# Attention hash as four full-height products behind a value product, with the output turned two blocks later

### What does this kernel compute?

```python
q_bits = (np.einsum('bhsd,dk->bhsk', q, proj) > 0).astype(np.int64)
k_bits = (np.einsum('bhsd,dk->bhsk', k, proj) > 0).astype(np.int64)
powers = 2 ** np.arange(n_bits)
mask = np.sum(q_bits * powers, axis=-1)[:, :, :, None] == np.sum(k_bits * powers, axis=-1)[:, :, None, :]
scores = np.where(mask, scale * np.matmul(q, k.transpose(0, 1, 3, 2)), -1000000000.0)
attn = np.exp(scores - np.max(scores, axis=-1, keepdims=True))
attn = attn / (np.sum(attn, axis=-1, keepdims=True) + 1e-09)
return np.matmul(attn, v)          # q, k, v: (2, 8, 768, 64), proj: (64, 6)
```

### Which lines change?

Queries and keys of a head are also laid out on the host as one 128 x 768 array (queries on partitions 0 to 63, keys on 64 to 127) and loaded by a DMA of their own into the part of `x_sb` that is written last. The hash becomes four products of 128 rows x 32 columns of weights (block diagonal, `pair_w`), each over 192 columns, into bank 7; they are issued at the end of p = 2, behind the second half of the value product, instead of eight products of 64 x 32 in p = 4. The bits are taken at the start of p = 3 on VectorE (128 x 192 instead of 128 x 384) and placed by eight DMAs instead of four, one head earlier. The output is turned in p = 5 instead of p = 3, into bank 7. The first head keeps its hash in p = 4, and the last head its turning in p = 3.

```diff
+            def load_pair(n):
+                sp.dma_start(pair_qk, hash_dram[bass.ds(n, 1), :, :].rearrange("a p s -> p (a s)")).then_inc(pair_in, DMA)
...
+            def place_bits(n, r, m):
                 sp.wait_ge(bits_scaled, n)
+                sp.wait_ge(scores_ready, m * TILES + TILES)
                 for j in range(NQ):
+                    for w, stack in enumerate((stack_a2, stack_b2)):
+                        at = j * QUAD + w * (QUAD // 2)
+                        sp.dma_start(stack[r][D:D + QUAD // 2, j * QT:(j + 1) * QT].bitcast(F32),
+                                     bits[at:at + QUAD // 2, 0:QT].bitcast(F32)).then_inc(bits_in[r], DMA)
...
             def body(m, r, k):
+                if within(m, 2) and (not isinstance(m, int) or m > 0):
+                    pool.wait_ge(k_low, m + 2)
+                    pool.wait_ge(k_again, m + 2)
+                    scale_bits(m + 2, QT, pair_times)
...
+            def pair_hashes():
+                for j in range(NQ):
+                    last = nc.tensor.matmul(pair_ps[j * QUAD:(j + 1) * QUAD, :], pair_w, pair_qk[:, j * QT:(j + 1) * QT],
+                                            start=True, stop=True)
+                last.then_inc(hash_ready, 1)
...
-                    transpose_probs(m, p, hashes_can_run)
+                    transpose_probs(m, p)
...
                     if p == 2 and within(m, -1):
                         times_v(m - 1, 1 - r, 1)
-                    if p == HALF and within(m, -1):
-                        transpose_o(m - 1)
-                    if hashing:
-                        hashes(both)
+                    if p == (TILES - 2 if first_head(m) else 2) and within(m, 2):
+                        pe.wait_ge(hash_taken, m + 2)
+                        pe.wait_ge(pair_in, (m + 1) * DMA)
+                        pair_hashes()
+                    if p == turn_at(m) and within(m, -1):
+                        if within(m, 2):
+                            pe.wait_ge(hash_taken, m + 3)
+                        if isinstance(m, int) and m == HEADS - 1:
+                            pe.wait_ge(x_scaled, m - 1)
+                        transpose_o(m - 1, turned_ps)
...
+            def take_pair_hashes():
+                nc.vector.tensor_scalar(bits[:, 0:QT], pair_ps, 0.0, pair_less, ALU.is_gt, ALU.subtract)\
+                    .then_inc(hash_taken, 1)
...
                 for p in range(TILES):
+                    if p == HALF and within(m, 2) and not first_head(m):
+                        next_bits(m, r, k)
                     if p + 2 < TILES or within(m, 1):
                         mins(*target(m, r, k, p))
...
-                    if p == HALF and within(m, -1):
-                        scale_o(m - 1, 1 - r, k + r - 1)
-                    if p == TILES - 2 and within(m, 2):
-                        dve.wait_ge(hash_ready, m + 3)
-                        dve.wait_ge(bits_in[1 - r], (k + 1) * NQ * DMA)
-                        take_hashes()
+                    if p == turn_at(m) and within(m, -1):
+                        scale_o(m - 1, 1 - r, k + r - 1, turned_ps)
```

More of the change, by code:

```diff
@@ L34, with kernel_program @@
 DMA = 16
-def kernel_program(nc, qk, v, consts, phi, w1, w2, w_in, w_out, out):
+def kernel_program(nc, qk, v, hash_in, late, consts, phi, w1, w2, w_in, w_out, out):
     B, H, _, _, S = qk.shape
@@ L64, in kernel_program @@
     v_dram = v.rearrange("b h p n -> (b h) p n")
+    hash_dram = hash_in.rearrange("b h p s -> (b h) p s")
     with ExitStack() as ctx:
@@ L88, in kernel_program @@
         proj_w = const[:, P + SL:P + SL + QUAD]
-        q_scale, k_scale, bit_less, bit_times = [const[:, P + SL + QUAD + c:P + SL + QUAD + c + 1] for c in range(4)]
-        pair_sum = const[:, P + SL + QUAD + 4:P + SL + QUAD + 4 + 2 * SL]
+        q_scale, k_scale, bit_less, bit_times, pair_less, pair_times = [
+            const[:, P + SL + QUAD + c:P + SL + QUAD + c + 1] for c in range(6)]
+        pair_w = const[:, P + SL + QUAD + 6:P + SL + QUAD + 6 + QUAD]
         ones = sb("ones", [P, P])
@@ L127, in kernel_program @@
         x_flat = x_sb[:, :, :, :].rearrange("p n t f -> p (n t f)")
+        pair_qk = x_sb[:, PAIRS - 1, :, :].rearrange("p t f -> p (t f)")
         SLOTS = 12
@@ L162, in kernel_program @@
         phi_sb = small[:, 0:CH * SL].rearrange("p (c s) -> p c s", c=CH)
+        pair_sum = small[:, HC // 2:HC // 2 + 2 * SL]
         d_high = small[:, 0:SL]
@@ L189, in kernel_program @@
         hash_ps = ps[:, 6:8, 0:HC // 2]
+        QT = S // NQ
+        pair_ps = ps[:, 7, 0:QT]
+        turned_ps = ps[:, 7, 0:HC]
         ones_set = sem("ones_set")
@@ L211, in kernel_program @@
         late_bits = sem("late_bits")
+        pair_in = sem("pair_in")
         bits_in = [sem(f"bits_in{r}") for r in range(2)]
@@ L304, in place, with first_head, turn_at, placed @@
             return HALF * r + p if p < HALF else HALF + p
+        def first_head(m):
+            return isinstance(m, int) and m == 0
+        def turn_at(m):
+            return HALF if isinstance(m, int) and m == HEADS - 1 else TILES - 1
+        def placed(r, k):
+            return k * 2 * NQ * DMA + (NQ if r else 2 * NQ) * DMA
         def target(m, r, k, p):
@@ L441, in load_v, with place_first_bits @@
                              v_dram[bass.ds(n, 1), :, :].rearrange("a p n -> p (a n)")).then_inc(v_in[r], DMA)
-            def place_bits(n, r):
+            def load_pair(n):
+                sp.dma_start(pair_qk, hash_dram[bass.ds(n, 1), :, :].rearrange("a p s -> p (a s)")).then_inc(pair_in, DMA)
+            def place_first_bits():
+                sp.wait_ge(bits_scaled, 1)
+                for j in range(NQ):
+                    sp.dma_start((stack_a2, stack_b2)[j % 2][1][D:D + QUAD, (j // 2) * HC:(j // 2 + 1) * HC].bitcast(F32),
+                                 bits[j * QUAD:(j + 1) * QUAD, :].bitcast(F32)).then_inc(bits_in[1], DMA)
+            def place_bits(n, r, m):
                 sp.wait_ge(bits_scaled, n)
+                sp.wait_ge(scores_ready, m * TILES + TILES)
                 for j in range(NQ):
-                    sp.dma_start((stack_a2, stack_b2)[j % 2][r][D:D + QUAD, (j // 2) * HC:(j // 2 + 1) * HC].bitcast(F32),
-                                 bits[j * QUAD:(j + 1) * QUAD, :].bitcast(F32)).then_inc(bits_in[r], DMA)
+                    for w, stack in enumerate((stack_a2, stack_b2)):
+                        at = j * QUAD + w * (QUAD // 2)
+                        sp.dma_start(stack[r][D:D + QUAD // 2, j * QT:(j + 1) * QT].bitcast(F32),
+                                     bits[at:at + QUAD // 2, 0:QT].bitcast(F32)).then_inc(bits_in[r], DMA)
             w1_halves = w1.rearrange("e (h c p) n -> p (e h) c n", p=P, h=2)
@@ L464, in _ @@
             sp.dma_start(nat_v[:, 0, :, :].rearrange("p t d -> p (t d)"), v_dram[0]).then_inc(v_in[0], DMA)
+            load_pair(2)
             sp.wait_ge(hash_ready, 1)
@@ L471, in body @@
             def body(m, r, k):
-                if within(m, 1):
-                    place_bits(m + 1, 1 - r)
+                if isinstance(m, int) and m == 0:
+                    place_first_bits()
                 if within(m, 2) and (not isinstance(m, int) or m > 0):
-                    sp.wait_ge(hash_ready, m + 2)
                     sp.wait_ge(k_again, m + 2)
                     load_qk(m + 2, r, both)
+                if within(m, 3):
+                    sp.wait_ge(hash_ready, m + 3)
+                    load_pair(m + 3)
                 if within(m, 1):
@@ L492, in body @@
                 elif isinstance(m, int) and m == HEADS - 1:
-                    sp.wait_ge(bits_in[1], PAIRS * NQ * DMA)
+                    sp.wait_ge(bits_in[1], placed(1, PAIRS - 1))
                     sp.dma_start(phi_sb, phi.rearrange("(c p) s -> p c s", p=P)).then_inc(phi_in, DMA)
+                    sp.dma_start(pair_sum, late).then_inc(phi_in, DMA)
                     sp.wait_ge(scores_ready, HEADS * TILES)
@@ L497, in body @@
                     fill(sp, 9)
+                if within(m, 2):
+                    place_bits(m + 2, r, m)
             heads(sp, body)
@@ L542, in low_k, with scale_bits @@
                     .then_inc(k_low, 1)
-            def scale_bits(n):
+            def scale_bits(n, cols, times):
                 pool.wait_ge(hash_taken, n + 1)
-                nc.gpsimd.tensor_tensor(bits[:, :], bits[:, :], bit_times.broadcast_to([P, HC]), ALU.mult)\
+                nc.gpsimd.tensor_tensor(bits[:, 0:cols], bits[:, 0:cols], times.broadcast_to([P, cols]), ALU.mult)\
                     .then_inc(bits_scaled, 1)
@@ L563, in _ @@
             pool.wait_ge(k_low, 2)
-            scale_bits(1)
+            scale_bits(1, HC, bit_times)
             pool.wait_ge(bits_scaled, 1)
@@ L576, in body @@
                     low_q(m + 2, r, both)
-                    scale_bits(m + 2)
+                    if isinstance(m, int) and m == 0:
+                        scale_bits(m + 2, QT, pair_times)
```

(70 more changed lines are left out.)

### What does the profiler show before the change?

The page is one execution under the profiler, slowest core; times in us unless marked ns, Lnnn a source line. Parts: engine busy times, 40 slices in busy tenths (PEclk is TensorE's granted clock), DMA queues, the critical chain, the costliest instruction groups (busy, mean ns, idle before and its releaser), DMA issues.

```text
span 436.5 us, 8329 instructions
## 1 busy us (share of the span) xinstructions
PE 429.5 (98%) x3011; PEld 319.7 (73%) x3011; DVE 276.6 (63%) x609; ACT 239.4 (55%) x480; POOL 132.1 (30%) x102
## 2 busy tenths in 40 slices
PE   8999999999999999999999999999999999999996
PEld 7777776776876867767776754468888888888885
DVE  4867686687766776676753611068986856656661
ACT  6877787778777787787864411158732322132121
POOL 3857755587555865568000000000000000000000
PEclk9999999999999999999999999999999999999999
DMA  5654555444644456457519499991000200020002
GB/s 174 203 198 159 169 190 148 147 148 179 195 137 157 135 191 197 116 178 228 203 24 343 164 364 400 401 394 53 0 2 0 98 0 2 0 96 2 0 2 96
DMA packets 28185, 64.31 MB, mean 147 GB/s; under 512 B 3072, under 2 KB 7168, under 8 KB 28160
## 3 DMA queue, kind: packets, MB, share of 16 engines
q1 hardware_dynamic: 28016, 63.58, 42.1%
q10 hardware_dynamic: 144, 0.39, 0.3%
HBM read 57.87 MB, written 3.15 MB: 140 GB/s over the span
## 4 chain that ended last, share of the span: by engine, by line
PE 94%; DVE 2%; ACT 2%; DMA 1%; issue 0%; SPq 0%; ACTq 0%
PE ps L614 17%; PE ps L636 15%; PE ps L626 13%; PE ps L913 10%; PE ps L915 10%; PE ps L914 10%; PE ps L801 3%; PE ps L822 3%; PE ps L890 3%; PE ps L604 2%; DVE low_raw L1082 1%; ACT arena L940 1%; DMA arena<-in_qk 1%; PE ps L645 1%; PE ps L686 1%; PE ps L877 1%
## 5 line engine op out<-in xcount | busy, mean ns | idle before, releaser
L1082 DVE TENSOR_REDUCE low_raw<-ps 128x1 f32<-128x768 f32 x96 | 91.5, 953 | 58.6 <-PE ps L614 58.0
L940 ACT ACTIVATE arena<-ps,exp_bias,exp_scale 128x768 f32<-128x768 f32 x96 | 95.3, 992 | 13.0 <-DVE exp_scale L1085 9.6
L614 PE MATMUL ps<-stack_b,stack_a 128*128 128x384 f32 (+1 forms) x380 | 91.6, 362 | 1.3 <-ACT arena L940 1.0
L934 ACT COPY arena<-ps 128x384 f32<-128x384 f32 x144 | 63.7, 477 | 34.2 <-PE ps L626 34.2
L614 PEld LDWEIGHTS ps<-stack_b,stack_a 128*128 128x128 f32 (+1 forms) x380 | 61.8, 189 | 25.1 <-ACT arena L940 23.7
L626 PE MATMUL ps<-const,arena 128*128 128x128 f32 x576 | 78.9, 272 | 0.4 <-ACT arena L934 0.3
L913 PE MATMUL ps<-w_high,g_high 128*128 128x512 f32 x192 | 74.8, 390 | 0.0
L915 PE MATMUL ps<-w_high,g_low 128*128 128x512 f32 x192 | 74.7, 389 | 0.0
L914 PE MATMUL ps<-w_low,g_high 128*128 128x512 f32 x192 | 74.7, 389 | 0.0
L626 PEld LDWEIGHTS ps<-const,arena 128*128 128x128 f32 x576 | 68.7, 140 | 4.5 <-ACT arena L940 0.5
L1051 ACT ACTIVATE arena<-ps 128x512 f32<-128x512 f32 x48 | 28.5, 598 | 75.1 <-PE ps L890 75.0
(11 more groups left out here) (126 smaller groups left out, 412.2 us busy)
## 6 DMA issues: line engine op xcount, KB each, us to landing
ring_lo<-in_moe_w SPq DMA_DIRECT2D x6, 2048.0 KB, 12.6
ring_lo<-in_moe_w SPq DMA_DIRECT2D x12, 1024.0 KB, 5.3
arena<-in_qk SPq DMA_DIRECT2D x31, 384.0 KB, 3.5
arena<-in_moe_w SPq DMA_DIRECT2D x3, 2048.0 KB, 8.5
arena<-in_v SPq DMA_DIRECT2D x16, 192.0 KB, 2.4
ring_lo<-in_moe_w_in SPq DMA_DIRECT2D x2, 1536.0 KB, 16.1
out<-ring_lo SPq DMA_DIRECT2D x12, 256.0 KB, 2.1
x_sb<-in_moe_w SPq DMA_DIRECT2D x2, 1024.0 KB, 6.4
```

Source lines behind the costliest of these rows:

```text
L614: last = nc.tensor.matmul(s_ps[p % 2][:, c, :], a[r][0:used, rows], b[r][0:used, cols], start=(a is stack_a1), stop=(a is stack_a2))
L934: nc.scalar.copy(probs_t[:, place(r, p), b * HALF:(b + 1) * HALF, :], ring[b].rearrange("p (a s) -> p a s", a=HALF)).then_inc(t_taken[b], 1)
L940: nc.scalar.activation(probs[:, p % 2, :].rearrange("p (c s) -> p c s", c=2), s_ps[p % 2], ACT.Exp, bias=exp_bias[:, r, p:p + 1], scale=ex ...
L1082: nc.vector.tensor_reduce(low, s_ps[p % 2], axis=AX.XY, op=ALU.min).then_inc(min_found, 1)
```

### How long did it take before?

| what | value |
| --- | --- |
| time, median of 3 | 438.9 us |
| profiled execution | 438.32 us, span 436.5 us, clock 1.0 |
| TensorE (PE) busy | 429.5 us, 98% |
| VectorE (DVE) busy | 276.6 us, 63% |
| ScalarE (ACT) busy | 239.4 us, 55% |
| GpSimd (POOL) busy | 132.1 us, 30% |
| chain that ended last, by engine | PE 94%, DVE 2%, ACT 2%, DMA 1% |

### Did it help?

Slower: a run takes 2.2% more time than it did.

The changed kernel took 447.63 us, the median of four runs (446.85 to 450.24), beside 438.8 us before (also a median of four): a ratio of 1.0219, 95% interval 1.0202 to 1.0235. It is 8.8 us slower, where 5.1 were forecast, and lies above the range (441.3 to 446.0).

What follows compares the result with a forecast made beforehand. The prediction took TensorE, busy 98%, and the scores-minimum-exp loop as limits. 13 heads at 0.43 us add 5.6 us, less 0.5 for the start and the head before the last: 443.9 us, range 441.3 to 446.0.

Steps and rivals of the forecast that it cites:

- The main cause: Steady head, p = 3 to 5: the exp loop keeps them at 5.16 us against 5.13; each of 13 heads gains 0.43 us.
- The price of the hash: End of p = 2: eight full-height hash instructions take 0.3 to 0.5 us, added where TensorE has no idle time.
- such a step falling away: Hash on TensorE: one change of shape goes, so it needs less than today's 0.62 us.
- Moving the turning from p = 3 to p = 5: Steady head: the 0.31 us turning moves to the sixth block; blocks four to six take 5.16 us against 5.13, nothing saved.
- a little comes back at the start: At the start and in the head before the last, some time returns; 0.5 us taken off.
- the longer bit placement by DMA: Placing the hash bits by DMA takes longer but has slack; no time was added for it.

### Why the forecast had the direction and the head right, and the size wrong

**The main cause, as forecast.** The hash was moved out of a stretch that TensorE has to wait through anyway. A head has six blocks, p = 0 to 5. A block of scores passes minimum and exp before the block after next may start, and that loop takes 3.45 us; two bare blocks of TensorE take 2.8. In the kernel before, the turning of the output in p = 3 and the hash in p = 4 filled p = 3 to 5 with work: 5.13 us, no wait, and 3.42 us from p = 4 to the next head, just the loop's length. In the changed kernel p = 3 to p = 5 takes 3.45 us with neither of them, ended by the exp, and the three blocks last 5.16 us; the hash adds 0.47 us behind a value product, where TensorE has no idle time. A steady head went from 13.80 to 14.26 us, 0.46 more; the forecast was 0.43. Over 13 heads that is 6.0 of the 8.8 us (forecast 5.6). With the hash back in p = 4, everything else of the change kept and the weight load of the first head issued later, the head is 13.79 us and the kernel took 440.43 us; with only the hash in p = 2 instead, it took 445.45 us.

**The price of the hash.** The forecast put eight full-height instructions at 0.3 to 0.5 us; they take 0.47 where 0.62 stood before, in a block with nothing else in it. In the first head, which hashes in p = 4 in both kernels, the hash to the next scores is 0.46 us in the new form (20.50 to 20.96) and 0.48 in the old (20.41 to 20.89). So half the instructions save 0.02 us. The trace shows why: the new hash is two rounds of four records that start 7 ns apart (133.414, 133.421, 133.428 and 133.434 us, the next round from 133.601), the old one two rounds of eight that start 7 ns apart (from 130.865 and 131.051). The rounds are 186 to 187 ns apart in both; what was saved had run side by side already. The Trainium skill, page "TensorE: Matmul & The Clock Gate", section "Part 3: Packing small matmuls — row/col tiling", says that products of few columns run side by side when their outputs lie at different groups of 32 partitions; this trace agrees. The other 0.15 us of the difference between 0.62 and 0.47 went with the place: behind transposes the hash starts 0.75 us after the first of them (130.12 to 130.87), where scores start after 0.59 (132.16 to 132.75); behind a value product it starts after 2.08 us (145.59 to 147.67) and scores after 2.09 (140.57 to 142.66). The forecast had counted on such a step falling away.

**Moving the turning from p = 3 to p = 5 costs nothing and gains nothing, as forecast.** With the turning back in p = 3 the steady head took 14.23 us, like that of the changed kernel (14.26): then the loop from p = 4 to the next head binds (3.42 us). That the medians agree as well (447.5 and 447.6 us) is in part luck, since three of those four runs had a lower clock. With the turning in p = 4, inside the gap, the kernel took 443.0 us, since its 0.31 us disappeared in the wait (3.44 us from p = 3 to p = 5 with it, 3.45 without) and the steady head became 13.93 us. This is the clearest sign that the loop, not TensorE's work, sets the length of these blocks.

**The step that failed: the start.** The forecast said that "a little comes back at the start" and in the head before the last, and took off 0.5 us, and that the longer bit placement by DMA has slack, a term put at nothing. In the steady heads it has slack: nothing waited there. In head 1 it has none, and that head lost 2.5 us; nothing came back at either end. Of the 3.7 us by which the forecast was short, 2.5 are this wait, 0.5 what was taken off, 0.4 the steady heads (6.0 for 5.6) and 0.4 the expert layers. In the first head the bit copies are issued from 23.4 to 28.9 us, behind a 2 MB weight load issued at 21.95, and they landed about 6 us after issue. In the kernel before, the same load went out at 17.58 us, the four copies six us later (23.61 to 26.0), and they landed in 1.9. The bits of the next head are now due in p = 3, at 31.8 us, in the same buffer: VectorE could not write them until 34.74, the minimum of the scores stood behind it, and TensorE with them. With the weight load issued behind the bits, the copies landed in 1.8 us, head 1 got its 2.5 us back, and the kernel took 445.45 us, 2.2 less; 1.0 us went again in the two heads behind it, whose q and k now stood behind the load. The order of issue was to be seen in the diff, where the placing of the bits had moved from the head of the body to its end; the forecast looked at the number of copies only.

The Trainium skill, page "DMA: Bandwidth & Descriptors", section "Queues, rings and completion order", says that each DMA engine consumes descriptors in ring order. By that, small copies behind a 2 MB load wait for it; the two landing times, 6.1 and 1.8 us, agree.

**What lies outside both.** The expert layers waited 0.36 us for a weight load that was on time before. None of the five variants shows this wait in its trace, so it belongs to neither the hash nor the turning as such; what delayed the load stays open. The kernel with the hash in p = 4 and the weight load behind the bits is still 0.4% slower than the one before (interval 0.26 to 0.55%), with the same steady head. By the trace, head 2 makes the most of it: q and k land late behind the moved weight load, TensorE waits 1.5 us for GpSimd, and the head lasts 15.50 us instead of 13.79. No run took that load out of the way to confirm it.

### What carries over to other kernels?

Where two engines alternate and one waits at a fixed point of each round, work placed in that wait is free, and moving it to a place with no wait costs its full time: look for the pair of blocks whose length does not follow their work, and compute what is left there once the work is gone. A copy that frees a buffer must be issued ahead of a large load on the same queue, above all in the first rounds, where the distances between stages are shorter than in the steady ones; then look at what the load delays in its new place, here 1.0 of the 2.5 us won. An experiment that puts one thing back should leave the order of all other engines as it is.

### What did the runs show of the hardware?

A stall of TensorE can be followed by a stretch at half clock, and then costs more than itself. In the kernel with the turning in p = 3, TensorE stood idle for 2.04 us in head 1, and right after it the granted clock fell to half, the 1.2 GHz level. Busy time of the engines by stretch of that kernel (the number behind POOL's is the granted clock, then the DMA share and GB/s):

```profile
33.00:35.00 2.00, 0.38 (x4) 0.14 (x2) 0.05 (x1) 0.86 (x2) 0.00 (x0) 1.00 1.00 321
35.00:37.00 2.00, 1.58 (x8) 1.49 (x9) 1.97 (x5) 0.43 (x1) 1.24 (x2) 0.77 0.94 294
37.00:39.00 2.00, 2.00 (x10) 2.00 (x9) 1.82 (x5) 1.64 (x4) 2.00 (x2) 0.50 0.53 208
39.00:41.00 2.00, 2.00 (x14) 1.86 (x14) 1.23 (x3) 1.46 (x5) 1.95 (x2) 0.87 0.28 100
```

The transposes there took 1.48 us for six instead of 0.82. The same fall stands in the trace of the kernel with the hash in p = 4 and the bits scaled late, after TensorE stood idle for 1.69 us in head 1 (clock 0.50 from 35 to 37 us). In the profiled execution of the changed kernel, with waits of 1.65 and 1.04 us in head 1, the clock stayed at 1.0. So a stall of this length may or may not be followed by the fall. The changed kernel's four runs also differ in clock: two with a mean clock of 1.0 took 446.85 and 447.23 us, those with 0.995 and 0.992 took 448.04 and 450.24. With the stall of head 1 removed (the weight load issued behind the bits), all four runs lay between 445.36 and 445.68 us. That the fall comes in head 1 in those two slower runs too is likely but was not seen, since only the execution at 447.23 us has a trace. The Trainium skill, page "TensorE: Matmul & The Clock Gate", section "Part 1: The HAM clock gate", says that the clock is gated to half when the engine has been idle; the rows above agree, and the changed kernel's trace shows that a wait of 1.65 us need not bring it about.
